# Causal attention with five block rows a pair, done in four steps: rows 0 and 1 become one step, and other work on TensorE stands behind the turned probabilities

### Which function is being tuned?

```python
B, H, S, D = 4, 8, 576, 64          # q, k, v: (B, H, S, D) float32
scores = q @ k.T / sqrt(D)          # per head; causal mask
a = softmax(scores); local = a @ v
q_p = where(q > 0, q, exp(q) - 1) + 1
mem_out = (q_p @ M_prev) / ((q_p @ z_prev)[..., None] + 1e-6)
g = sigmoid(beta)                   # per head
attn = g * mem_out + (1 - g) * local
x = attn as (2304, 512) rows        # then two layers of 8 experts, each row to one expert
```

### What does the change do?

Rows 0 and 1 are one step: their score tiles lie side by side in the same PSUM banks, one wide product lays the mask on both diagonals, and the value product of key block 0 serves both rows at once. A pair has four steps, and every step two jobs of turned probabilities in the ring. On TensorE the turned probabilities of step s-2 now stand ahead of the turns, the memory product and the output turn, and in the ring too. The three stand in steps 1, 2 and 3 of a pair instead of 2, 3 and 4. ScalarE copies turned probabilities and takes exponentials ahead of the query copy, and VectorE takes the maxima ahead of its other work of the step. The value product still follows the scores by three steps.

```diff
-        STEPS = NP * NT
-
-        def prob_jobs(i):
-
-            if i < 2:
-                return [(None, 0, i + 1)]
-            if i < NT - 1:
-                return [(0, 0, i + 1), (1, 0, i + 1)]
-            return [(None, 0, NT - 1), (None, NT - 1, NT)]
-
-        JOBS_BEFORE = [0]
-        for i in range(NT):
-            JOBS_BEFORE.append(JOBS_BEFORE[-1] + len(prob_jobs(i)))
-        PJ = JOBS_BEFORE[NT]
+        NS = NT - 1
+        STEPS = NP * NS
+        ROWS = [(0, 1)] + [(i,) for i in range(2, NT)]
+
+        def prob_jobs(t):
+
+            if t < NS - 1:
+                blocks = [(i, kb) for i in ROWS[t] for kb in range(i + 1)]
+                return [(h, blocks) for h in range(2)]
+            return [(None, [(NT - 1, kb) for kb in range(NT - 1)]), (None, [(NT - 1, NT - 1)])]
...
         def turns_at(s):
-            return s // NT + 1 if s % NT == 2 and s // NT + 1 < NP else None
+            return s // NS + 1 if s % NS == 1 and s // NS + 1 < NP else None
 
         def mem_at(s):
             if s == STEPS:
                 return NP - 1
-            return s // NT - 1 if s % NT == 3 and 0 < s // NT < NP else None
+            return s // NS - 1 if s % NS == 2 and 0 < s // NS < NP else None
...
         def out_at(s):
             if s == STEPS + 3:
                 return NP - 1
-            return s // NT - 1 if s % NT == 4 and 0 < s // NT < NP else None
+            return s // NS - 1 if s % NS == 3 and 0 < s // NS < NP else None
...
         ring_jobs = [("turn", 0, part) for part in range(3)]
         for s in range(STEPS + 4):
+            if 2 <= s < STEPS + 2:
+                p, t = divmod(s - 2, NS)
+                ring_jobs += [("prob", p, (t, j)) for j in range(2)]
             if turns_at(s) is not None:
                 ring_jobs += [("turn", turns_at(s), part) for part in range(3)]
             if mem_at(s) is not None:
                 ring_jobs += [("mem", mem_at(s), j) for j in range(2)]
             if out_at(s) is not None:
                 ring_jobs += [("out", out_at(s), j) for j in range(2)]
-            if 2 <= s < STEPS + 2:
-                p, i = divmod(s - 2, NT)
-                ring_jobs += [("prob", p, (i, j)) for j in range(len(prob_jobs(i)))]
...
+                if s >= 2:
+                    keep_probs(*divmod(s - 2, NS))
+                p, t = divmod(s, NS)
+                if p == NP:
+                    continue
+                act.wait_ge(maxed, s + 1)
+                if t < NS - 1:
+                    for h in range(2):
+                        for n, i in enumerate(ROWS[t]):
+                            at = prob_at[i] + h * KW[i]
+                            src = score_ps[s % 2][:, h, n * P:n * P + KW[i]]
+                            nc.scalar.activation(probs[:, at:at + KW[i]], src, ACT.Exp,
+                                                 bias=nmax[:, p % 2, i, h:h + 1],
+                                                 accum_out=den[:, p % 2, i, h:h + 1]).then_inc(exped, 1)
+                else:
+                    nc.scalar.activation(probs[:, prob_at[NT - 1]:prob_at[NT - 1] + S].rearrange("p (a k) -> p a k", a=2),
+                                         score_ps[s % 2][:, :, 0:HALFW], ACT.Exp, bias=nmax[:, p % 2, NT - 1, 0:1],
+                                         accum_out=den[:, p % 2, NT - 1, 0:1]).then_inc(exped, 1)
                 if turns_at(s) is not None:
                     keep_q(turns_at(s))
-                if s >= 2:
-                    keep_probs(*divmod(s - 2, NT))
-                p, i = divmod(s, NT)
-                if p == NP:
-                    continue
-                if i == 3 and p + 1 < NP:
+                if t == 2 and p + 1 < NP:
...
                 nc.vector.tensor_copy(oT[:, cols], out_ps[:, 0:ST] if last else out_ps[:, :]).then_inc(out_kept, 1)
 
             for s in range(STEPS + 4):
-                p, i = divmod(s, NT)
-                if out_at(s) is not None:
-                    keep_local(out_at(s))
+                p, t = divmod(s, NS)
                 if p < NP:
 
                     dve.wait_ge(scored, s + 1)
-                    if i < NT - 1:
-                        nc.vector.tensor_reduce(nmax[:, p % 2, i, :], score_ps[s % 2][:, :, 0:KW[i]], X, ALU.max,
-                                                negate=True).then_inc(maxed, 1)
+                    if t < NS - 1:
+                        for n, i in enumerate(ROWS[t]):
+                            last = nc.vector.tensor_reduce(nmax[:, p % 2, i, :], score_ps[s % 2][:, :, n * P:n * P + KW[i]], X,
+                                                           ALU.max, negate=True)
+                        last.then_inc(maxed, 1)
                     else:
-                        nc.vector.tensor_reduce(nmax[:, p % 2, i, 0:1], score_ps[s % 2][:, :, 0:HALFW], XY, ALU.max,
+                        nc.vector.tensor_reduce(nmax[:, p % 2, NT - 1, 0:1], score_ps[s % 2][:, :, 0:HALFW], XY, ALU.max,
                                                 negate=True).then_inc(maxed, 1)
                 if s == 0:
                     make_phi(0)
-                if i == 1 and p:
-                    keep_out(p - 1, False)
                 if turns_at(s) is not None:
                     keep_turned(turns_at(s))
-                if i == 2 and p:
+                if t == 1 and p:
+                    keep_out(p - 1, False)
+                if mem_at(s) is not None:
+                    keep_memory(mem_at(s))
+                if t == 2 and p:
                     scale_local(p - 1)
                     keep_out(p - 1, True)
-                if mem_at(s) is not None:
-                    keep_memory(mem_at(s))
-                if i == 4 and p + 1 < NP:
+                if out_at(s) is not None:
+                    keep_local(out_at(s))
+                if t == 3 and p + 1 < NP:
                     make_phi(p + 1)
...
                     last.then_inc(turned, 1)
 
             def scores(s):
-                p, i = divmod(s, NT)
+                p, t = divmod(s, NS)
                 if s >= 2:
 
-                    pe.wait_ge(exped, exps_to(*divmod(s - 2, NT), 1))
-                if i == 0:
+                    pe.wait_ge(exped, exps_to(*divmod(s - 2, NS), 1))
+                if t == 0:
                     pe.wait_ge(q_kept, p + 1)
                     pe.wait_ge(turned_kept, 2 * p + 2)
                 dst = score_ps[s % 2]
+                for n, i in enumerate(ROWS[t]):
+                    for h in range(2):
+                        d = slice(h * D, (h + 1) * D)
+                        nc.tensor.matmul(dst[:, h, n * P:n * P + KW[i]], qT[p % 2][d, i * P:(i + 1) * P], kT[p % 2][d, 0:KW[i]],
+                                         start=n == 0, stop=False)
                 for h in range(2):
-                    d = slice(h * D, (h + 1) * D)
-                    nc.tensor.matmul(dst[:, h, 0:KW[i]], qT[p % 2][d, i * P:(i + 1) * P], kT[p % 2][d, 0:KW[i]],
-                                     start=True, stop=False)
-                for h in range(2):
-
-                    last = nc.tensor.matmul(dst[:, h, i * P:(i + 1) * P], identb[:, :], causal[:, :], start=False, stop=True)
+                    if t == 0:
+                        last = nc.tensor.matmul(dst[:, h, :].rearrange("p (a k) -> p a k", a=2)[:, :, 0:P], identb[:, :],
+                                                causal[:, :].unsqueeze(1).to_broadcast([P, 2, P]), start=False, stop=True)
+                    else:
+                        i = ROWS[t][0]
+                        last = nc.tensor.matmul(dst[:, h, i * P:(i + 1) * P], identb[:, :], causal[:, :], start=False, stop=True)
                 last.then_inc(scored, 1)
...
+            def turn_probs(p, t, j):
+                hd, blocks = prob_jobs(t)[j]
+                pe.wait_ge(exped, exps_to(p, t, 1 if hd is None else hd))
+                wait_bank("prob", p, (t, j))
+                dst = bank("prob", p, (t, j))
+                for n, (i, kb) in enumerate(blocks):
+                    r = ST if kb == NT - 1 else P
+                    at = prob_at[i] + (hd or 0) * KW[i] + kb * P
+                    last = nc.tensor.transpose(dst[0:r, n * P:(n + 1) * P], probs[:, at:at + r], ident[:, :])
                 last.then_inc(pturned, 1)
 
-            def values(p, i):
-                if i == 0:
+            def values(p, t):
+                if t == 0:
 
                     pe.wait_ge(v_loaded[p % 2], (p // 2 + 1) * 16 * 3)
                     if p:
                         pe.wait_ge(out_kept, 2 * p)
-                if i == NT - 1:
+                if t == NS - 1:
                     pe.wait_ge(out_kept, 2 * p + 1)
-                pe.wait_ge(pkept, prob_job(p, i, len(prob_jobs(i)) - 1) + 1)
+                pe.wait_ge(pkept, prob_job(p, t, 1) + 1)
+                src = pT[:, (p * NS + t) % 2]
+                i = ROWS[t][-1]
                 for kb in range(i + 1):
                     for h in range(2):
```

(98 more changed lines are left out.)

### What did one profiled run look like?

How to read it: one execution, slowest core, us unless ns; L and a number is a source line. 1 busy time by engine, 2 the same in 40 slices (tenths; PEclk the granted TensorE clock), 3 DMA queues, 4 the chain that set the end, 5 groups by cost and what they waited for, 6 DMA issues and landing times.

```text
span 849.2 us, 14271 instructions
## 1 busy us (share of the span) xinstructions
PE 769.2 (91%) x5294; PEld 547.0 (64%) x5295; DVE 253.7 (30%) x666; ACT 257.3 (30%) x693; POOL 138.6 (16%) x140
## 2 busy tenths in 40 slices
PE   6999999999998947999999247999999999999994
PEld 3666666666663346787786146777767686867672
DVE  4676576676753360110110160000000000101000
ACT  4657566666664401122122101111101011111110
POOL 3122122221210021121121101111101111111110
PEclk9999999999999957999999657999999999999998
DMA  5246456475516000568753241011018751010100
GB/s 116 46 114 176 113 151 181 104 193 139 133 33 227 1 4 3 199 228 298 285 217 142 77 188 37 29 36 35 28 32 324 300 214 37 30 32 32 37 25 12
DMA packets 103947, 97.79 MB, mean 115 GB/s; under 512 B 72088, under 2 KB 76760, under 8 KB 103904
## 3 DMA queue, kind: packets, MB, share of 16 engines
q1 hardware_dynamic: 96640, 86.62, 32.2%
q0 software_dynamic: 5856, 10.56, 4.0%
q10 hardware_dynamic: 1408, 0.04, 0.1%
HBM read 91.09 MB, written 12.97 MB: 123 GB/s over the span
## 4 chain that ended last, share of the span: by engine, by line
PE 85%; DMA 4%; DVE 4%; SPq 3%; issue 2%; POOL 0%; ACT 0%; POOLq 0%; DVEq 0%
PE out_ps L1251 24%; PE pS L1236 20%; PE ring L1236 7%; PE out_ps L1090 6%; PE pS L1034 5%; PE ring L1064 4%; PE pS L1172 2%; DMA w<-in_k_dram 2%; PE pS L1195 2%; PE pS L1050 2%; PE ring L1016 2%; PE ring L1200 2%; PE ring L1101 2%; SPq L399 1%; PE ring L1145 1%
## 5 line engine op out<-in xcount | busy, mean ns | idle before, releaser
L1251 PE MATMUL out_ps<-w,probs 128*128 128x512 f32 x496 | 218.0, 592 | 0.0
L1236 PEld LDWEIGHTS pS<-probs,w 128*128 128x128 f32 x1488 | 173.2, 195 | 13.1 <-issue 10.1
L1236 PE MATMUL pS<-probs,w 128*128 128x128 f32 x1488 | 175.0, 278 | 2.3 <-ACT probs L690 2.3
L1251 PEld LDWEIGHTS out_ps<-w,probs 128*128 128x128 f32 x496 | 91.8, 190 | 103.8 <-issue 103.8
L704 ACT ACTIVATE probs<-pS 128x256 f32<-128x256 f32 x93 | 35.6, 383 | 331.0 <-PE pS L1236 331.0
L633 ACT COPY pT<-ring 128x512 f32<-128x512 f32 (+3 forms) x128 | 59.7, 493 | 70.0 <-PE ring L1064 57.7
L988 DVE TENSOR_SCALAR pT<-out_ps,this_gate 128x512 f32<-128x512 f32 x22 | 16.5, 751 | 189.0 <-PE out_ps L1251 189.0
L553 POOL DMA_INDIRECT probs<-x_mid,next_ids x33 | 33.8, 1025 | 239.2 <-PE ring L1200 130.3
L659 ACT ACTIVATE probs<-pS,nmax 128x128 f32<-128x128 f32 (+3 forms) x128 | 66.4, 528 | 2.3 <-DVE nmax L825 2.3
L1090 PE MATMUL out_ps<-pT,w 128*64 128x128 f32 (+2 forms) x960 | 64.8, 267 | 0.8 <-DVE w L815 0.8
L825 DVE TENSOR_REDUCE nmax<-pS 128x2 f32<-128x256 f32 (+1 forms) x64 | 52.6, 822 | 42.5 <-PE pS L1038 42.4
(11 more groups left out here) (174 smaller groups left out, 706.4 us busy)
## 6 DMA issues: line engine op xcount, KB each, us to landing
w<-in_moe_w_dram SPq DMA_DIRECT2D x128, 512.0 KB, 6.6
w<-in_q_dram SPq DMA_DIRECT2D x32, 128.0 KB, 4.7
w<-in_k_dram SPq DMA_DIRECT2D x32, 128.0 KB, 4.1
w<-in_v_dram SPq DMA_DIRECT2D x32, 128.0 KB, 2.4
x_mid<-x SPq DMA_DIRECT2D x8, 512.0 KB, 3.3
probs<-x_mid,next_ids POOLq DMA_INDIRECT x33, 3.3
w<-in_q_dram SPq DMA_DIRECT2D x16, 32.0 KB, 4.5
w<-in_k_dram SPq DMA_DIRECT2D x16, 32.0 KB, 4.2
```

What stands on the lines that cost most here:

```text
L1236: last = nc.tensor.matmul(h_ps[f // 2][:, f % 2 * U:(f % 2 + 1) * U], w1_sb[n][:, c, f * P:(f + 1) * P], xT[:, c, :], start=c == 0, stop=c ...
L1251: last = nc.tensor.matmul(y_ps[:, :], hT[:, f, :], w2_sb[n][:, f, :], start=f == 0, stop=f == FC - 1)
```

### How fast was the old version?

| What | before |
|---|---|
| median of 3 runs (lowest, highest) | 851.48 us (849.61, 853.5) |
| the profiled execution, its span | 850.95 us, 849.2 us |
| granted TensorE clock over the span | 0.945 |
| TensorE busy in 25 to 245 us, least and most of a 20 us stretch | 18.54 and 19.93 us |
| the same stretches, VectorE, least and most | 11.57 and 14.62 us |
| the same stretches, ScalarE, least and most | 11.14 and 13.66 us |
| stretch of 18.54 us (85 to 105 us): granted clock | 0.91 |
| all waits of TensorE in 25 to 250 us | 1.8 us, 3 times, longest 1.4, on a load of keys |

### What was predicted before the run?

TensorE was taken to set the pace in attention, with key loads becoming the cycle in about 12 pairs. 851.5 - 8 (saved work) - 3 (waits already there) + 36 (waits) + 12 (lower clock), about 888; predicted 886 us, range 864 to 904.

### Did it help?

The changed kernel is slower: 893.23 us (median of 6 runs, 889.41 to 898.54) against 851.3 us (6 runs, 849.61 to 853.5), a ratio of 1.05 with a 95% interval of 1.0459 to 1.0541.

What follows compares the result with a forecast made beforehand.

Steps and rivals of the forecast that it cites:

- The length of the chain: SyncE's load queue, gating values to landed keys: about 10.5 us, some 2 more behind a store, against 8.3 us available.
- The lower clock: TensorE in attention after each key wait: lower granted clock costs about 1.5 us per wait, 12 to 18 us, partly uncertain.
- The gain: TensorE work removed in attention: some 0.5 us a pair, 8 us over 16 pairs, all on the path.
- one drain between kinds of work fewer: TensorE in each pair: with two wide mask products for four, one drain fewer saves 0.35 us or so.
- The way to the other side: Key loads in attention: they land within 8.3 us, the saved work stands, about 844 us; chance of faster 0.09.

### Why was the prediction right?

The prediction was 886 us, range 864 to 904, and slower with a chance of 0.88; measured were 893.23 us.

**The main cause** is the distance in time from a pair's last values, which gate the load queue, to the next turns, which need the queries and keys that stand in that queue. The change moved the turns one iteration ahead of those values; before, they stood in the same one. So the distance fell from 12.5 to about 8 us, while the loads need 10 us, or 12 with a store in front. The keys came late in 12 of 16 pairs, and TensorE waited 36.1 us for them in all. With nothing changed but the queries and keys loaded one pair earlier, the four-step kernel took 837.74 us in place of 893.23, without a wait on a key load behind the first pair's.

**The length of the chain.** The forecast took 10.5 us, and 2 us more with a store, from 5.7 us of issues and one landing time of 4.95 us. Against a distance of 8.3 us this gave seven waits of 2.2 and five of 4.2; measured were seven of 1.59 to 2.68 (2.3 in the mean) and five of 3.88 to 4.40 (4.0). So the waits were forecast well, but partly by luck. At the two pairs read the chain took 10.0 and 11.9 us and the distance 7.9: both had been put too long by about as much, which cancels in the wait. Inside the chain the issues took longer than forecast (6.7 us without a store) and the landing was shorter (3.3). The 4.95 us came from a pair with a store ahead, and from a 128 KB load; the forecast laid it on the 32 KB load whose issue begins at the moment from which it counts, so the sum was not hurt. A chain of issues and landings that has slack in one profile could be priced from that profile, here to some 0.6 us, since the queue repeats it issue by issue.

**Why the chain is that long.** A part of the weights, and in every other pair a store, stand between the gate and the keys. With them behind the keys and the gate left alone, a 128 KB load of keys landed 2.5 us after its issue in the median, for 4.0, and the kernel took 838.88 us with 1.7 us of waits. The Trainium skill, in "DMA: Bandwidth & Descriptors", section "Queues, rings and completion order", says that each DMA engine consumes the descriptors of a ring in order. The trace agrees as far as it shows: the same loads land sooner when less is queued ahead of them, 2.5 against 4.0 us. Whether it is the order in the ring or the shared bandwidth that delays them is not shown.

**The lower clock** was the term that was sized too low. The forecast named 12 to 18 us and put 12 into its sum; measured are 16.5 us, the 52.6 us by which 12 pairs are too long less the 36.1 of waits. They lie in the ten pairs whose granted clock fell behind the wait (0.69 to 0.84 over 10 us); the two at 1.00 lost nothing more. Behind a wait of 4.40 us the granted clock was 0.50 for 4.45 us, and that pair lost 1.99 us beyond its wait. Behind waits of 2.18 and 1.59 us it stayed at 1.00, while behind one of 2.13 us it fell. The Trainium skill, in "TensorE: Matmul & The Clock Gate", section "What's actually happening", has the clock gate at half rate, 1.2 GHz, for an array that has been idle. The trace agrees on the level, 0.50, and on its coming behind idle time.

**The gain** was on the path, as forecast, and larger: 8 us forecast, 12.1 us between the four-step and the five-step kernel when both load a pair earlier. Per pair 0.61 us were saved, where 0.5 had been forecast. The values of rows 0 and 1 took 0.80 us for 0.96, as forecast; their scores and mask, 0.86 and 0.33 us for 0.42, 0.22, 0.63 and 0.22 (1.19 for 1.49), saved 0.30. The turned probabilities of the two rows took 0.66 us for 0.41 and 0.44, and saved 0.19. The forecast had put 0.35 on the mask products and on one drain between kinds of work fewer; no run shows the drain by itself. 16 times 0.61 is 9.8; the other 2.3 us were not taken apart, but nearly all of the gain lies in the attention, since the router of the two profiled executions begins 11.55 us apart (246.35 and 257.90).

**The sum, again.** The four-step kernel without late keys takes 837.7 us, and the 12 pairs add 52.6, together 890.3; the profiled execution took 889.41. The median is 3.8 us higher; the other five executions were granted a slightly lower clock (0.914 to 0.921, for 0.923 in the profiled one). The forecast sum, 888 us, came this close partly by luck: the gain was put 4.1 us too low and the lower clock 4.5 us too low, and these go opposite ways.

**The way to the other side** was that the loads land within 8.3 us, at about 844 us. They do so once the weights and the store are out of their way, and the time is then 838.88 us; in the change as made they don't.

**That no part of the change but its order against the queue is needed for the loss** is shown from the other side too. The kernel before, five steps and all, with its load gate moved some 4.6 us later, waited 41.6 us on keys and took 927.01 us. It was executed once. It is also the largest miss: 890 to 910 us were expected, because its lower clock was priced like that of the change, at most 1.5 us a wait, and it cost 2.7. One such stretch at 0.51 lasted 9.0 us behind a wait of 4.44. Why it lasts twice as long there is open.

### What carries over to other kernels?

When work moves between steps of a pipeline, look not only at the engine that does it but at every queue that is gated by one step and needed by another: the distance from the gate to the need is a budget, and here it shrank from 12.5 to 8 us against a chain of 10 to 12. A wait of 1.4 us in the profile of before, in a pair with a store ahead of its loads, was the sign that there this budget was spent already. Such a chain is mended in the queue, by issuing the loads a pair earlier or by issuing what is needed first ahead of what is needed late; either made a 5% loss into a gain of 1.6%.

### What was not expected of the hardware?

The time lost behind a late load is more than the wait, and by an amount that the wait doesn't set. Waits of 2.13 and 2.18 us were followed by a fallen and by a full clock, and waits of 4.40 and 4.44 us, in two kernels, by 4.45 and 9.0 us at half the clock. Over a kernel it came to 1.4 us a wait (16.5 us for 12) in one and 2.7 us (35.3 for 13) in the other.
